# Locality-sensitive attention with two dense stages: GpSimd makes the projection weights, the first head's codes use two banks and two DMA queues, and the first dense product waits for its own inputs

## The chip, the cores and the metric

One core of one Trainium2 chip. The metric is the device time of one execution in microseconds (us). The kernel before took 597.73 us, the median of 3 runs (597.56 to 599.26).

## What is computed

Three stages in fp32, batch 2, 768 positions, 16 heads in all of size 64, model width 512.

```python
# attention, per batch and head; proj is 64 x 6
q_bits, k_bits = (q @ proj > 0), (k @ proj > 0)
mask = bucket(q_bits)[:, None] == bucket(k_bits)[None, :]
scores = where(mask, q @ k.T / 8, -1e9)
x = softmax(scores) @ v
# channel mixing; x_prev is x moved by one position
xk, xr = mu_k * x + (1 - mu_k) * x_prev, mu_r * x + (1 - mu_r) * x_prev
y = sigmoid(xr @ w_r) * (maximum(xk @ w_k, 0) ** 2 @ w_v)
# spatial gating
h = maximum(y @ w_in, 0); u, g = split(h)
out = (u * (w_spatial @ normalise(g) + b_spatial)) @ w_out
```

## The kernel before

Every engine has one program, written out by hand, and semaphores tie them together. Products of fp32 data are made of three TensorE products: each operand is split into a high part, rounded to the float32r type, and a low part (what is left).

**Attention** goes head by head (16) and tile by tile (six tiles of 128 queries against 768 keys, `TILES` = 96 in all). One pass of the main loop `s` on each engine is one tile:
- SP (`load`, `place`, L270 to L290) loads q and k of a head as 64 + 64 rows of `raw`, and once they are split it copies the parts into the operands `xq`, `xk`, `yq`, `yk` by six DMAs of 192 KB (`place`). Rows 64 to 127 of xq and xk carry the codes of the buckets, so that the mask comes out of the score product itself.
- TensorE (PE): `bit_products` (L469) multiplies the split q and k by the projection weights `z_w` into the bank `m_ps`; `code_product` (L483) turns 24 rows of bits into codes, two halves one after the other through the same bank; `score_tile` (L488), `turn_pair` (transposes, L502) and `values` (L514) follow.
- ACT (`threshold`, `key_codes`, `query_codes`, L645 to L661) takes the sign of the bits, makes the codes of keys and queries out of `m_ps`, and then the exponentials (`exponential`, L663) and the high parts of the turned tiles.
- VectorE (DVE) finds the row extremes (`row_minimum`), the low parts and the sums; GpSimd (POOL) splits q, k and v of the next heads (`split_qk`, `split_v`), scales the outputs into `x_t` and splits the weights.

For head 0 the split is DVE's (L805 to L810, semaphore `first_split`). DVE also builds `z_w` (L812 to L827): a memset, a product of the 6 columns of proj with a sign per row, four copies into place for the high parts and four differences for the low parts. PE waits for all of the constants and for this set-up (L528, L529) ahead of its first product; so does POOL (L411), ahead of the split of head 1.

**Between attention and channel mixing** eight mixing steps make the split inputs `xm_hi`, `xm_lo` of the first of four slices (ACT `mixing_step` L692, DVE `mixing_step` L876); step i ends with `mixed` = i + 1. The first five are spread over the last passes of the main loop.

**Channel mixing** (PE, L560 to L586) runs four times, once per slice: eight groups of 12 matmuls with w_k into the eight banks, four groups with w_r, and four groups of 24 with w_v. The first group waits for `r_done` (L564), then for each `mixed` in turn; the fifth waits for `x2_done` (L567), which DVE raises after its mixing steps, and in later passes after its four products `x_t` (L925). ACT makes relu and square of each group, DVE the square again and the low part `k2_lo` (`square`, `k_lo`), and both then do the mixing steps of the next slice. POOL meanwhile splits w_v (8 pairs of operations) and w_in (4 pairs), behind the last head's output (L431 to L437).

```python
            act.sem_inc(r_done, 1)                 # L725, behind all mixing steps

            act.wait_ge(x_ready, ALL_X)            # L727
```

Of the kernel before, what the change touches and what calls it, by code (L numbers as in the profile page):

```python
# [40 lines left out]
def build(nc, q_t, k_t, v, proj, mu_k, mu_r, w_k, w_v, w_r, w_in, w_sp_t, b_sp, w_out, consts, out, B):  # L41
# [3 lines left out]
    n_bits = proj.shape[1]  # L45
# [11 lines left out]
    with ExitStack() as ctx:  # L57
# [72 lines left out]
        proj_raw = at("proj_raw", [P, n_bits], F32)  # L130
        proj_signed = at("proj_signed", [P, n_bits], F32)
# [54 lines left out]
        const_loaded = sem("const_loaded")  # L186
        mu_loaded = sem("mu_loaded")
# [63 lines left out]
        CONST_LOADS = 4 * 16  # L251
# [17 lines left out]
        def _(sp):  # L269
# [6 lines left out]

            def place(h):
# [3 lines left out]
                done, before = (first_split, 0) if h == 0 else (splits, SPLITS * (h - 1))  # L281
# [31 lines left out]
            load(1)  # L313
            load_v(0)
            load_v(1)
            place(0)
            load(2)
# [40 lines left out]
        def _(pool):  # L358
# [51 lines left out]

            pool.wait_ge(set_up, SET_UP)  # L411
            split_qk(1)
# [55 lines left out]
        def _(pe):  # L468
            def bit_products(h):  # L469

                b = h % 2
                if h == 0:
                    pe.wait_ge(first_split, SPLITS)
                else:
                    pe.wait_ge(splits, SPLITS * h)
# [12 lines left out]
            def score_tile(g):  # L488
# [150 lines left out]
        def _(act):  # L639
            act.dma_start(proj_raw[0:D, :], proj).then_inc(const_loaded, 16)  # L640
            act.dma_start(proj_raw[D:P, :], proj).then_inc(const_loaded, 16)
# [55 lines left out]

            act.wait_ge(set_up, SET_UP)
            threshold(0)
            for c in range(2):  # L700
                key_codes(0, c)
                query_codes(0, c)
            for s in range(TILES + TO_VALUES):
# [4 lines left out]
                if s < TILES:  # L708
                    exponential(s)
                if h + 1 < n_heads:  # L710
# [307 lines left out]
```

## Time and profile before

| | |
|---|---|
| median of 3 runs | 597.73 us |
| the profiled execution | 597.7 us |
| its span, first to last instruction | 595.9 us |
| mean granted TensorE clock | 0.989 |
| PE busy | 93% of the span |
| DVE, ACT, POOL busy | 61%, 56%, 40% |
| attention, to the last value product | 0 to 266 us |
| channel mixing, first product | 273.6 us |

The profile is of one execution. A row of the timeline gives start, duration, engine, line, operation, what it writes and reads, and in brackets how long the engine was idle ahead of it and what ended that; the chain of waits gives start, duration and the instruction that held up the end.

### The profile page before, as it was taken

How to read it: one execution, taken by the hardware profiler on the slowest of the kernel's cores; microseconds unless marked ns; L12 is line 12 of the kernel's file. 1: busy time of each engine (PE TensorE's matmuls, PEld its weight loads, DVE VectorE, ACT ScalarE, POOL GpSimd, SP SyncE). 2: the span in 40 equal slices, each digit the busy share in tenths (PEclk: the TensorE clock that was granted, in tenths of full speed). 3: DMA queues.
4: the chain of work that ended last, by engine and by line, in shares of the span. 5: the costliest groups of instructions: out<-in, count | busy, mean ns of one | idle time of the engine just before them, and what ended most of it. 6: DMA issues, size and time to landing. Idle time of an engine off the chain costs nothing.

```text
span 595.9 us, 9235 instructions
## 1 busy us (share of the span) xinstructions
PE 556.1 (93%) x3200; PEld 521.7 (88%) x3200; DVE 366.1 (61%) x631; ACT 336.2 (56%) x683; POOL 241.0 (40%) x220
## 2 busy tenths in 40 slices
PE   1799999999999989956999999999999999999997
PEld 1689889988998889846999999999988999889996
DVE  3488888888888888985987354364113454034440
ACT  2699989989998989864536454544202421224212
POOL 3634487766776573227970000000399280000000
PEclk9999999999999999996999999999999999999999
DMA  9969866666666654114000000000331000200002
GB/s 208 262 179 285 154 142 147 147 147 147 147 147 145 148 120 107 27 28 167 2 2 0 0 0 0 0 0 1 99 119 40 0 1 4 102 1 1 1 10 97
DMA packets 34232, 49.66 MB, mean 83 GB/s; under 512 B 16144, under 2 KB 18448, under 8 KB 34192
## 3 DMA queue, kind: packets, MB, share of 16 engines
q1 hardware_dynamic: 33744, 48.96, 32.9%
q8 instruction: 22, 0.36, 0.4%
q10 hardware_dynamic: 448, 0.20, 0.2%
q14 instruction: 18, 0.15, 0.2%
HBM read 23.93 MB, written 3.19 MB: 46 GB/s over the span
## 4 chain that ended last, share of the span: by engine, by line
PE 76%; DVE 9%; ACT 6%; issue 3%; DMA 3%; POOL 1%; SPq 1%; ACTq 0%; POOLq 0%; DVEq 0%
PE st L555 26%; PE turn L555 16%; PE turn L510 6%; PE o_ps L525 6%; PE st L499 6%; PE o_ps L555 6%; PE m_ps L555 6%; PE m_ps L480 3%; DVE turned_lo L839 3%; DVE row_min L833 2%; DMA recip_rows<-recips 2%; ACT prob L670 2%; ACT turned_hi L677 2%; ACT xq L660 1%; DVE wa_hi L864 1%
## 5 line engine op out<-in xcount | busy, mean ns | idle before, releaser
L833 DVE TENSOR_REDUCE row_min<-st 128x1 f32<-128x768 f32 x96 | 91.4, 952 | 32.6 <-PE st L499 32.6
L839 DVE TENSOR_TENSOR turned_lo<-turn,turned_hi 128x384 fp32r<-128x384 f32 x192 | 97.4, 548 | 8.6 <-ACT turned_hi L677 8.3
L677 ACT ACTIVATE turned_hi<-turn 128x384 fp32r<-128x384 f32 x192 | 84.1, 489 | 17.2 <-PE turn L510 16.0
L670 ACT ACTIVATE prob<-st,row_min 128x768 f32<-128x768 f32 x96 | 86.9, 905 | 10.2 <-DVE row_min L833 9.3
L510 PE MATMUL turn<-ident,prob 128*128 128x128 f32 x576 | 81.6, 277 | 3.9 <-DVE turned_lo L839 3.8
L525 PE MATMUL o_ps<-turned_hi,v_pair 128*128 128x384 f32 x192 | 73.7, 384 | 6.4 <-DVE o_sb L848 3.6
L510 PEld LDWEIGHTS turn<-ident,prob 128*128 128x128 f32 x576 | 65.4, 140 | 15.7 <-issue 10.1
L525 PE MATMUL o_ps<-turned_lo,v_pair 128*128 128x384 f32 x192 | 64.5, 336 | 0.0
L426 POOL TENSOR_SCALAR x_hi<-x_t 128x384 fp32r<-128x384 f32 x16 | 9.2, 577 | 128.3 <-PE st L555 116.2
L499 PE MATMUL st<-xk,xq 128*128 128x384 f32 x192 | 50.3, 343 | 2.5 <-ACT xq L660 1.3
L555 PE MATMUL st<-xm_hi,wa_hi 128*128 128x384 f32 x128 | 44.1, 345 | 7.5 <-ACTq L725 7.5
L499 PE MATMUL st<-yk,yq 128*128 128x384 f32 x192 | 49.7, 339 | 0.0
L397 POOL TENSOR_TENSOR x_t<-o_sb,recip_b 64x768 f32<-64x768 f32 x16 | 29.6, 1852 | 45.1 <-DMA recip_b<-recip_rows 44.9
L525 PEld LDWEIGHTS o_ps<-turned_hi,v_pair 128*128 128x128 f32 x192 | 36.3, 189 | 11.3 <-DVE o_sb L848 7.1
L869 DVE SCALAR_TENSOR_TENSOR shifted<-x_t,one_minus_mu,scaled_x 128x384 f32<-128x384 f32 x32 | 24.5, 774 | 32.6 <-ACT scaled_x L685 32.6
L555 PE MATMUL st<-xm_lo,wa_hi 128*128 128x384 f32 x128 | 43.9, 343 | 0.0
L555 PE MATMUL st<-xm_hi,wa_lo 128*128 128x384 f32 x128 | 43.9, 343 | 0.0
L394 POOL TENSOR_TENSOR o_sb<-o_sb,o_moved 64x768 f32<-64x768 f32 x16 | 29.5, 1844 | 35.0 <-DMA o_moved<-o_sb 29.5
L913 DVE TENSOR_TENSOR square<-relu_k 128x384 f32<-128x384 f32 x32 | 24.6, 770 | 30.8 <-ACT relu_k L734 30.3
L499 PEld LDWEIGHTS st<-xk,xq 128*128 128x128 f32 x192 | 35.1, 190 | 3.1 <-issue 1.7
L525 PEld LDWEIGHTS o_ps<-turned_lo,v_pair 128*128 128x128 f32 x192 | 36.3, 189 | 0.0
L499 PEld LDWEIGHTS st<-yk,yq 128*128 128x128 f32 x192 | 35.1, 189 | 0.0
(202 smaller groups left out, 1371.1 us busy)
## 6 DMA issues: line engine op xcount, KB each, us to landing
raw<-in_q_t SPq DMA_DIRECT2D x16, 192.0 KB, 4.7
raw<-in_k_t SPq DMA_DIRECT2D x16, 192.0 KB, 4.7
v_raw<-in_v SPq DMA_DIRECT2D x16, 192.0 KB, 4.8
xk<-part_hi SPq DMA_DIRECT2D x16, 192.0 KB, 3.3
xq<-part_hi SPq DMA_DIRECT2D x16, 192.0 KB, 3.6
yk<-part_hi SPq DMA_DIRECT2D x16, 192.0 KB, 3.8
yq<-part_hi SPq DMA_DIRECT2D x16, 192.0 KB, 4.0
yq<-part_lo SPq DMA_DIRECT2D x16, 192.0 KB, 4.1
```

The source lines that it names most:

```text
L394: pool.tensor_tensor(o_sb[rows, b, :], o_sb[rows, b, :], o_moved[rows, :], ALU.add).then_inc(o_summed, 1)
L397: pool.tensor_tensor(x_t[rows, first:first + 2, c, 1:1 + HALF], o_sb[rows, b, :].rearrange("p (n q) -> p n q", n=2), recip_b[rows, :].rear ...
L499: mm = pe.matmul(st[g % 2][:, c, 0:HALF], lhs[:, rows], rhs[:, c * HALF:(c + 1) * HALF], start=first, stop=not first)
L510: mm = pe.matmul(turn[n][:, t * P:(t + 1) * P], prob[:, (GROUP * g + t) % T, keys], ident[:, :], start=True, stop=True, is_transpose=True)
L525: mm = pe.matmul(o_ps[:, 0:HALF], v_pair[h % 3][:, 2 * i + n, :], rhs[:, u % 3, cols], start=first, stop=last)
L555: mm = pe.matmul(ps, a(k), c(k), start=(k == 0 and n == 0), stop=(k == tiles - 1 and n == 2))
L670: act.activation(prob[:, g % T, :].rearrange("p (c k) -> p c k", c=2), st[g % 2][:, :, 0:HALF], ACT.Exp, scale=-1.0, bias=row_min[:, t:t + ...
L677: act.activation(turned_hi[:, u % 3, n * HALF:(n + 1) * HALF], turn[n][:, 0:HALF], ACT.Copy).then_inc(hi_done, 1)
L833: dve.tensor_reduce(row_min[:, g % T:g % T + 1], st[g % 2][:, :, 0:HALF], AX_XY, ALU.min).then_inc(min_done, 1)
L839: dve.tensor_tensor(turned_lo[:, u % 3, cols], turn[n][:, 0:HALF], turned_hi[:, u % 3, cols].bitcast(F32), ALU.subtract).then_inc(lo_done, 1)
L869: dve.scalar_tensor_tensor(shifted[:, i % 2, :], x_t[:, n_slice(n), i % KT, 0:HALF], one_minus_mu[:, i:i + 1], scaled_x[:, i % 2, :], ALU. ...
L913: dve.tensor_tensor(square[:, g % 2, :], relu_k[:, g % 2, :], relu_k[:, g % 2, :], ALU.mult).then_inc(square_done, 1)
```

## The change

- The host spreads proj over a 128 x 2 x 128 array; ACT's queue loads it as `z_raw` (128 KB), first of three loads in place of four.
- POOL multiplies it by the sign, and splits it into `z_w`: three operations ahead of `split_qk(1)`. DVE's ten operations for it go.
- DVE makes part_lo of head 0 in two halves. PE's `first_bits` multiplies the high parts first and each low half as it comes; it no longer waits for the other constants.
- The two code products of head 0 go to two banks, `m_ps` and `o_ps`. ACT makes the key codes, DVE the query codes, each in the bank that the other is not in.
- Three of the six placements of head 0 are issued by ACT, behind an early activation with Exp; SP issues the other three ahead of `load_v(0)`, and load(2) ahead of `load_v(1)`.
- ACT raises `r_done` behind its last exponential; the waits of ACT and DVE for `x_ready` move from ahead of the first pass of channel mixing to ahead of the mixing steps of the next slice.

```diff
@@ sync
             load(0)
             load(1)
+            place_first()
             load_v(0)
+            load(2)
             load_v(1)
-            place(0)
-            load(2)
+            def place_first():
+                sp.wait_ge(first_split, 2)
+                sp.dma_start(xk[0][0:D, :].bitcast(F32), part_hi[D:P, 0, :].bitcast(F32)).then_inc(placed[0], 16)
+                sp.dma_start(xq[0][0:D, :].bitcast(F32), part_hi[0:D, 0, :].bitcast(F32)).then_inc(placed[0], 16)
+                sp.wait_ge(first_split, 4)
+                sp.dma_start(yq[0][0:D, :].bitcast(F32), part_lo[0:D, 0, :].bitcast(F32)).then_inc(placed[0], 16)
@@ gpsimd
             pool.wait_ge(set_up, SET_UP)
+            pool.wait_ge(z_loaded, 16)
+            pool.tensor_scalar(z_raw[:, :, :], z_raw[:, :, :], sign[:, 0:1], 1.0, ALU.mult, ALU.mult).then_inc(z_ready, 1)
+            pool.wait_ge(z_ready, 1)
+            pool.tensor_scalar(z_w[:, 0, :, :], z_raw[:, :, :], 1.0, 1.0, ALU.mult, ALU.mult).then_inc(z_ready, 1)
+            pool.wait_ge(z_ready, 2)
+            pool.tensor_tensor(z_w[:, 1, :, :], z_raw[:, :, :], z_w[:, 0, :, :].bitcast(F32), ALU.subtract).then_inc(z_ready, 1)
@@ tensor
+            def first_bits():
+                pe.wait_ge(z_ready, 3)
+                pe.wait_ge(first_split, 2)
+                halves_of = [slice(c * HALF, (c + 1) * HALF) for c in range(2)]
+                for c in range(2):
+                    pe.matmul(m_ps[:, 0:HALF], z_w[:, 0, c, :], part_hi[:, 0, halves_of[c]], start=(c == 0), stop=False)
+                    pe.matmul(m_ps[:, 0:HALF], z_w[:, 1, c, :], part_hi[:, 0, halves_of[c]], start=False, stop=False)
+                for c in range(2):
+                    pe.wait_ge(first_split, 3 + c)
+                    mm = pe.matmul(m_ps[:, 0:HALF], z_w[:, 0, c, :], part_lo[:, 0, halves_of[c]], start=False, stop=(c == 1))
+                mm.then_inc(misc_ready, 1)
+            def first_codes_products():
+                pe.wait_ge(const_loaded, CONST_LOADS)
+                pe.wait_ge(set_up, SET_UP + 1)
+                pe.wait_ge(misc_free, 1)
+                pe.matmul(m_ps[:, 0:HALF], pick[:, 0, :], bits[0][:, :], start=True, stop=True).then_inc(misc_ready, 1)
+                pe.matmul(o_ps[:, 0:HALF], pick[:, 1, :], bits[0][:, :], start=True, stop=True).then_inc(misc_ready, 1)
@@ score_tile
                     pe.wait_ge(misc_free, MISC_USES * (h + 1))
+                    if h == 0:
+                        pe.wait_ge(first_codes, 2)
-            pe.wait_ge(const_loaded, CONST_LOADS)
             pe.wait_ge(set_up, SET_UP)
-            bit_products(0)
-            code_product(0, 0)
-            code_product(0, 1)
+            first_bits()
+            first_codes_products()
@@ scalar
-            act.dma_start(proj_raw[0:D, :], proj).then_inc(const_loaded, 16)
-            act.dma_start(proj_raw[D:P, :], proj).then_inc(const_loaded, 16)
+            act.dma_start(z_raw[:, :, :], proj).then_inc(z_loaded, 16)
             act.wait_ge(set_up, SET_UP)
+            act.activation(warm[:, :], below_zero[:, :], ACT.Exp)
+            act.wait_ge(first_split, 2)
+            act.dma_start(yk[0][0:D, :].bitcast(F32), part_hi[D:P, 0, :].bitcast(F32)).then_inc(placed[0], 16)
+            act.dma_start(yq[0][D:P, :].bitcast(F32), part_hi[0:D, 0, :].bitcast(F32)).then_inc(placed[0], 16)
+            act.wait_ge(first_split, 4)
+            act.dma_start(yk[0][D:P, :].bitcast(F32), part_lo[D:P, 0, :].bitcast(F32)).then_inc(placed[0], 16)
             threshold(0)
-            for c in range(2):
-                key_codes(0, c)
-                query_codes(0, c)
+            act.wait_ge(misc_ready, 2)
+            act.activation(xk[0][D:P, 0:HALF], m_ps[0:D, 0:HALF], ACT.Sign, scale=-1.0, bias=code_bias[0:D, 0:1]).then_inc(misc_free, 1)
+            act.wait_ge(misc_ready, 3)
+            act.wait_ge(first_codes, 1)
+            act.activation(xk[0][D:P, HALF:S], o_ps[0:D, 0:HALF], ACT.Sign, scale=-1.0, bias=code_bias[0:D, 0:1]).then_inc(misc_free, 1)
             for s in range(TILES + TO_VALUES):
...
+                if s == TILES - 1:
+                    act.sem_inc(r_done, 1)
...
-            act.sem_inc(r_done, 1)
-            act.wait_ge(x_ready, ALL_X)
@@ channel_mixing of scalar and of vector
                 if not last:
+                    act.wait_ge(x_ready, ALL_X)
                     for i in range(2 * KT + 1):
                         mixing_step(n + 1, i)
@@ vector
-            dve.tensor_tensor(part_lo[:, 0, :], raw[:, 0, :], part_hi[:, 0, :].bitcast(F32), ALU.subtract).then_inc(first_split, 1)
+            for c in range(2):
+                cols = slice(c * HALF, (c + 1) * HALF)
+                dve.tensor_tensor(part_lo[:, 0, cols], raw[:, 0, cols], part_hi[:, 0, cols].bitcast(F32),
+                                  ALU.subtract).then_inc(first_split, 1)
             dve.wait_ge(const_loaded, CONST_LOADS)
             done_setup(dve.tensor_copy(pick[:, :, :], pick_raw[:, :, :]))
+            dve.wait_ge(misc_ready, 3)
+            dve.tensor_scalar(xq[0][D:P, HALF:S], o_ps[D:P, 0:HALF], float(n_bits), BIG, ALU.is_ge, ALU.mult).then_inc(first_codes, 1)
+            dve.wait_ge(misc_free, 2)
+            dve.tensor_scalar(xq[0][D:P, 0:HALF], m_ps[D:P, 0:HALF], float(n_bits), BIG, ALU.is_ge, ALU.mult).then_inc(first_codes, 1)
```

The memset of z_w and L814 to L827 are left out of DVE's program; DVE's wait for `x_ready` moves as ACT's does.

## Rows read from the trace of the kernel before

**Rows 1.** Page, busy time of each engine over the span.

```profile
PE 556.1 (93%) x3200; PEld 521.7 (88%) x3200; DVE 366.1 (61%) x631; ACT 336.2 (56%) x683; POOL 241.0 (40%) x220
```

**Rows 2.** Chain of waits of the opening: start us, us, what held the end up.

```profile
8.95 2.27 PE m_ps L480 x6
...
11.29 1.28 ACT L648
...
13.21 0.51 PE m_ps L486
13.75 0.57 ACT xk L655
...
16.81 1.62 PE st L499 x4
```

**Rows 3.** Timeline of the opening, all engines.

```profile
4.80 0.62 DVE L806 TENSOR_SCALAR raw<-raw,scale 128x768 f32<-128x768 f32 x1 [2.50 <-DMA raw<-in_k_t]
5.45 0.56 DVE L808 CAST part_hi<-raw 128x768 fp32r<-128x768 f32 x1
6.04 0.49 SPq L284 DMA_DIRECT2D xk<-part_hi  x1
...
9.16 0.70 SPq L290 DMA_DIRECT2D yk<-part_lo  x1
...
10.68 0.52 PE L480 MATMUL m_ps<-part_hi,z_w 128*128 128x384 f32 x1
...
12.75 0.51 POOL L382 TENSOR_SCALAR v_pair<-v_raw 128x384 fp32r<-128x384 f32 x1
...
13.35 1.00 POOL L384 TENSOR_TENSOR v_pair<-v_raw,v_pair 128x384 fp32r<-128x384 f32 x1
```

**Rows 4.** Timeline of the seam between attention and channel mixing, all engines.

```profile
265.72 0.34 PE L525 MATMUL o_ps<-turned_lo,v_pair 128*128 128x384 f32 x1
...
267.24 0.55 DVE L874 TENSOR_TENSOR xm_lo<-shifted,xm_hi 128x384 fp32r<-128x384 f32 x1
...
273.33 2.63 DVE L874 TENSOR_TENSOR xm_lo<-shifted,xm_hi 128x384 fp32r<-128x384 f32 x2
...
273.60 0.68 PE L555 MATMUL st<-xm_hi,wa_hi 128*128 128x384 f32 x1 [7.54 <-ACTq L725]
...
275.74 1.28 ACT L734 ACT_TABLE_LOAD   x1 [1.77 <-POOL x_t L399]
```

**Rows 5.** Busy time of each engine (us and instructions) in 45 to 250 us.

```profile
45.00:250.00 205.00, 197.73 (x1252) 181.32 (x1252) 180.98 (x315) 183.47 (x394) 127.54 (x111) 1.00 0.65 146
```

**Rows 6.** DMA issues of 0 to 16 us: KB each, us to landing.

```profile
pick_raw<-in_shape_constants ACTq DMA_DIRECT2D x1, 128.0 KB, 4.2
```

**Rows 7.** Page, DMA issues of the whole span: KB each, us to landing.

```profile
yq<-part_lo SPq DMA_DIRECT2D x16, 192.0 KB, 4.1
```

**Rows 8.** DMA queue of SP in 6 to 14.5 us: packets, MB, share of 16 engines.

```profile
q1 hardware_dynamic: 1194, 2.03, 102.9%
```

**Rows 9.** Chain of waits from the seam on.

```profile
273.60 11.41 PE st L555 x48
...
289.17 2.08 PE o_ps L555 x12
```

**Rows 10.** Busy time of PE, PEld, DVE, ACT, POOL, then the granted clock.

```profile
266.00:266.50 0.50, 0.06 (x1) 0.00 (x0) 0.02 (x1) 0.44 (x1) 0.00 (x0) 0.56 0.00 0
```

**Rows 11.** Timeline of DVE, 291 to 345 us.

```profile
298.76 4.06 DVE L917 TENSOR_TENSOR k_lo<-square,k_hi 128x384 fp32r<-128x384 f32 x2
...
312.51 0.62 DVE L869 SCALAR_TENSOR_TENSOR shifted<-x_t,one_minus_mu,scaled_x 128x384 f32<-128x384 f32 x1 [1.24 <-ACT scaled_x L685]
...
319.94 0.62 DVE L869 SCALAR_TENSOR_TENSOR shifted<-x_t,one_minus_mu,scaled_x 128x384 f32<-128x384 f32 x1 [0.77 <-ACT scaled_x L685]
...
323.03 0.55 DVE L925 TENSOR_TENSOR x_t<-m_ps,r_sb 128x384 f32 x1
```

**Rows 12.** Timeline of POOL, the last of its weight splits.

```profile
307.81 2.58 POOL L428 TENSOR_TENSOR wi_lo<-wi_raw,wi_hi 128x1024 fp32r<-128x1024 f32 x1
```

More of the change, by code:

```diff
@@ L129, in build @@
         pick = at("pick", [P, 2, P], BF16, 2)
-        proj_raw = at("proj_raw", [P, n_bits], F32)
-        proj_signed = at("proj_signed", [P, n_bits], F32)
+        z_raw = at("z_raw", [P, 2, P], F32)
+        warm = at("warm", [P, 1], F32)
         sign = at("sign", [P, 1], F32)
@@ L186, in build @@
         const_loaded = sem("const_loaded")
+        z_loaded = sem("z_loaded")
+        z_ready = sem("z_ready")
+        first_codes = sem("first_codes")
         mu_loaded = sem("mu_loaded")
@@ L249, in build @@
         y_stored = [sem("y_stored0"), sem("y_stored1")]
-        CONST_LOADS = 4 * 16
+        CONST_LOADS = 2 * 16
         SPLITS, MISC_USES, PLACED = 3, 3, 6 * 16
@@ L280, in place @@
                 q_rows, k_rows = slice(0, D), slice(D, P)
-                done, before = (first_split, 0) if h == 0 else (splits, SPLITS * (h - 1))
+                done, before = splits, SPLITS * (h - 1)
                 sp.wait_ge(done, before + 2)
@@ L468, in _ @@
         def _(pe):
+            def first_bits():
[15 more added lines that the diff above has]
+                pe.matmul(o_ps[:, 0:HALF], pick[:, 1, :], bits[0][:, :], start=True, stop=True).then_inc(misc_ready, 1)
             def bit_products(h):
                 b = h % 2
[L472 to L475, printed above, removed]
+                pe.wait_ge(splits, SPLITS * h)
                 need(pe, misc_free, MISC_USES * h)
@@ L801, in _ @@
             done_setup(dve.memset(minus_half[:, :], -0.5))
-            done_setup(dve.memset(z_w[:, :, :, :].bitcast(F32), 0.0))
-            dve.wait_ge(set_up, n_set[0])
+            assert n_set[0] == SET_UP, n_set[0]
+            dve.wait_ge(set_up, SET_UP)
             dve.wait_ge(loaded[0], 32)
@@ L904, in _ @@
             dve.sem_inc(x2_done, 1)
-            dve.wait_ge(x_ready, ALL_X)
             def channel_mixing(n, last=False):
@@ L919, in channel_mixing @@
                 if not last:
+                    dve.wait_ge(x_ready, ALL_X)
                     for i in range(2 * KT + 1):
@@ L973, in _ @@
                                           ALU.subtract).then_inc(g_done, 1)
-SET_UP = 11 + 2 + 8
+SET_UP = 10
 def shape_constants(D, n_bits, T):
@@ L990, in shape_constants, with spread_projection @@
     return c
+def spread_projection(proj, P=128):
+    D, n_bits = proj.shape
+    z = np.zeros((P, 2, P), proj.dtype)
+    for side in range(2):
+        for c in range(2):
+            row = (2 * c + side) * n_bits
+            z[side * D:(side + 1) * D, c, row:row + n_bits] = proj
+    return z
 def kernel(q, k, v, proj, moe_mu_k, moe_mu_r, moe_w_k, moe_w_v, moe_w_r, moe2_w_in, moe2_w_spatial, moe2_b_spatial,
@@ L998 @@
     B, H, S, D = q.shape
-    n_bits = proj.shape[1]
+    n_bits = proj.shape[-1]
     arrays = {
@@ L1014 @@
     out = nc.dram_tensor("out_dram", shape, F32, kind="ExternalOutput").ap()
-    build(nc, *aps, out, B)
+    build(nc, *aps, out, B, n_bits)
     result = run_bass_kernel_spmd(nc, [{f"in_{n}": a for n, a in arrays.items()}], core_ids=[0])
```

21 lines of the change are left out of this document (3 added, 18 removed).

## The prediction

> **What bounds the kernel now.** I read the page's busy shares first: TensorE (PE) is busy 93% of the span [rows 1], so a gain has to come from a place where PE stands still, and there are two large ones, each found in the chain of waits and then read instruction by instruction in the timeline.
>
> The first is the opening. The chain runs from the projection weights, made last on VectorE (DVE), through six bit products that start at 8.95 us, ScalarE's (ACT's) table load at 11.29, the first code product at 13.21 and the codes, to the first score tile at 16.81 [rows 2]. The timeline shows what else lies in that stretch: DVE scales and splits head 0 from 4.80 on, and SyncE's queue (SP) issues the six copies that place head 0 between 6.04 and 9.86, behind six loads [rows 3]. The second is the seam between attention and the dense products. PE's last value product starts at 265.72; PE then waits 7.54 us for ACT's signal, which comes only after all eight mixing steps, and starts at 273.60, while the fourth step's last operation ended at 267.79 and the eighth's at 275.96 [rows 4]. In front of and between them the attention stretch is full: PE busy 197.73 of 205 us, ACT 183.47, DVE 180.98 [rows 5].
>
> **Opening, part by part.** Removed from DVE: one memset, the sign product and eight small operations on z_w, off the path to the bits. Moved to GpSimd (POOL): three operations of 256 elements a row. POOL's rows for 384 elements are 0.51 us with one input and 1.00 with two [rows 3]; two thirds of them, with its fixed part some more, give about 0.40, 0.40 and 0.73, with two hand-overs of 0.1: 1.7 us. Their input is 128 KB instead of 1.5, issued first on ACT's queue at 0.73; the 128 KB of the picks took 4.2 us to land [rows 6], so I put it at 5.2 (at earliest 4.9; the load it competes with ended at 4.8). It shares the engines with head 0's q and k: 128 KB beside 384 delays them by 0.3 to 0.6 us, so DVE starts at 5.2 instead of 4.8. The weights are ready at 5.2 + 0.1 + 1.7 = 7.0, later than part_hi (5.2 + 0.62 + 0.03 + 0.56 = 6.4), and the six products start at 7.1. From there the rows of before repeat: 2.34 us to ACT's start (9.45), no table load now, since the warming Exp takes its 1.28 us while ACT is idle (if that cover failed, 1.3 more), 0.6 for the bits, so the first code product starts at 10.05; 0.54 to ACT, 0.58 for the first key codes. The second product goes into the other bank 0.3 behind, and DVE and ACT swap banks: two rounds of 0.6. The codes are done at 12.2, against 16.7.
>
> But a score tile also needs the six placements. The fifth copy of such a row of six lands 4.1 us after its issue [rows 7]; I take the same for the sixth, which is issued 3.1 us after the first (6.04 to 9.16 [rows 3]): 7.2 us from first issue to last landing. Between 6 and 14.5 us one queue alone held the transfer engines for 102.9% of their time [rows 8]: the engines are the limit, not the issue. With both queues issuing from 6.5, I take the same 7.2: landed at 13.7, first tile at 13.8, and **the opening gives 3.0 us**. The other bound is 12.3, at which the codes are done, if the two queues overlap: 4.5 us. The low one is 2.0, if the sign and split work of POOL and DVE delay each other and the bigger load costs its full 0.6. The Trainium skill, DMA: Bandwidth & Descriptors, section "Issuing engines are not separate DMA queues", speaks against this part: DMAs from different engines interleave on the same 16 engines, and only issue time is saved. By that rule the time is that of my sum; without it 1.5 us less. No run here shows two large streams at once.
>
> Moved past on SP: load_v(0) now stands behind three placements instead of ahead of six, load(2) ahead of load_v(1). POOL wants v of head 0 only after its split of head 1 (before: at 12.75 [rows 3]), and PE needs those values at the sixth tile, over 10 us later: nothing. ACT gets three DMA issues of 0.6 us ahead of the first threshold: 6.45 to 8.3, ready before 9.45. DVE's wait for the second product has only the first row minimum behind it. The clock: a matmul of the opening takes 0.52 us of PE [rows 3] where one at 265.72 takes 0.34 [rows 4]: it runs at 1.2 GHz, not 2.4; starting earlier they stay on it for as long or up to some us longer, in a stretch where ACT's exponentials set the pace. I take 0, within 0.5.
>
> **Seam, part by part.** ACT's signal moves from after its mixing steps to after the last exponential. PE then starts the first group right behind the values (266.1) and takes its four parts as they come; the fourth is ready at 267.8. Four groups of 12 matmuls at 2.08 us [rows 9] end by 274.5. Before, the same 48 took 11.41 us instead of 8.32 [rows 9], since the granted clock had fallen to 1.2 GHz just after 266 (mean 0.56 in that half microsecond [rows 10]), when PE had run in short pieces and then stood still. If it falls again, they end at about 277.4. The fifth group needs DVE's signal after the eighth step: 275.96. So the fifth starts at 276.0 instead of 285.01 [rows 9]: **up to 9.0 us**.
>
> Who is late next? DVE, and the profile shows why: while POOL splits weights, each DVE operation ends some 0.4 us after the POOL operation running beside it. The two k_lo behind 298.76 take 4.06 us [rows 11] where the like takes 0.55 [rows 4]; one operation of POOL takes 2.58 [rows 12]. POOL's splits stand still in time (they wait for the last head's output, which the change leaves), so DVE gets one operation through per POOL operation up to 307.81 + 2.58 = 310.4 [rows 12]. I went through that list: eight squares and eight k_lo, from 276.0 on, end at 294.8 instead of 302.8; the value products can start at 276.0 + 8 x 2.08 = 292.6 and need the eighth k_lo only at 296.2, so no wait. Then come the eight mixing steps of the second pass, two DVE operations each with ACT between: started at 294.8, four of their eight sums fall under POOL's last four pairs of operations, and the fifth sum is the one that ends at 310.4 + 0.4 = 310.8, where before it was the third (the fourth starts at 312.51). From there a step takes 1.86 us (312.51 to 319.94 in four steps [rows 11]). The pass ends with four products x_t, before at 323.03 + 0.55 = 323.6, now two steps earlier: 319.9. PE waits for exactly this ahead of the fifth group of the second pass, which stood at 285.01 + 20 x 2.08 = 326.6 before (four first products, four gates, four value products of double length, four first products of the second pass); it could be there at 276.0 + 20 x 2.08 = 317.6, or 318.1 with a short wait for the fourth step, and goes on at 319.9. **The seam gives 6.6 us**, and a low clock of up to 1.8 us in the first groups is hidden in that wait. Behind it no POOL work is left beside DVE, and every wait goes by PE's own progress. Bounds: 8.7 if DVE keeps up, 2.8 if it loses one whole POOL pair (4.0 us).
>
> The trace shows the blocking by its rows. The Trainium skill, SBUF — State Buffer, "Who interferes with whom", says that a VectorE operation with two SBUF inputs and a GpSimd operation that reads SBUF exclude one another for a whole instruction; by this the list above holds, by a mere sharing of bandwidth DVE would keep up and the seam would give 8.7.
>
> **Sum.** The profiled execution took 597.7 us, span 595.9 and 1.8 around it, the same as the median 597.73. 597.7 - 3.0 - 6.6 = 588.1.
>
> **Rivals.**
> 1. Transfers overlap, or DVE keeps up: 1.5 or 2.1 us more, 586.6 to 584.5 with both. For: no row excludes it; against: 102.9%, and the 4.06 us pair.
> 2. DVE slips under POOL: an operation that just misses a gap costs one step (1.86) or one pair (4.0): 590.0 to 592.1. For: several operations of my list fit with 0.3 us to spare. Against: nothing but the list.
> 3. Slower: the warming Exp brings a table without Sign. Before, the one load at 11.29 [rows 2] was chosen at a Sign and served Exp, Relu and Copy until 275.74 [rows 4]; now Exp chooses. If its table lacked Sign, each of the three Signs per head costs two loads of 1.28: 7.7 us a head, 115 in all; ACT's idle 21.5 of 205 us [rows 5] hides about 20: some 680. It decides from the second such load per head on. Against: the same table held both already.
> 4. Nothing gained: the z weights land late and the seam's DVE list falls back by two pairs: within 1.8 us of before, 596 or more. It needs both.
>
> **How the numbers follow.** Forecast 0.60, rival 1 0.15, rival 2 0.17, rival 3 0.04, rival 4 0.04. The measurement can tell 0.3%, 1.8 us, from no change. Faster by more than that are all but 3 and 4: 0.92; within it 0.04; slower 0.04. The range goes from both bounds of rival 1 to the low bounds of both parts together (597.7 - 2.0 - 2.8 = 592.9): 584.5 to 592.9.
>
> **What would show it.** First tile at 13.8 with its releaser a DMA, not ACT (12.3 and ACT would say that the queues overlap); first bit product near 7.1, released by POOL; no table load at the first Sign. Dense products right behind the last value product; fifth group about 276.0 in old time, 3 less in new; PE idle 1 to 2 us ahead of the second pass's fifth group, released by DVE's x_t. Wrong would be: a PE wait on DMA in heads 1 to 3 from the reordered loads, a wait for k_lo ahead of the first value products, or table loads between Exp and Sign.

## The result and the profile after

The changed kernel takes 590.46 us, the median of 5 runs (588.98 to 594.08), beside 597.56 for the kernel before on the same chip (596.81 to 599.26): a ratio of 0.9882 [0.9851, 0.9913], so 7.1 us less where 9.6 were forecast. The profiled execution is the fastest of the five, 588.98 us, with a span of 587.2.

The page of the kernel after, busy time of each engine, answers to [rows 1]:

```profile
PE 554.3 (94%) x3200; PEld 518.8 (88%) x3200; DVE 367.8 (63%) x624; ACT 334.0 (57%) x682; POOL 244.5 (42%) x223
```

The opening, timeline of all engines of the kernel after:

```profile
3.12 0.48 POOL L423 TENSOR_SCALAR z_raw<-z_raw,sign 128x256 f32<-128x256 f32 x1 [2.29 <-DMA z_raw<-in_proj]
...
4.17 0.72 POOL L427 TENSOR_TENSOR z_w<-z_raw,z_w 128x256 fp32r<-128x256 f32 x1
5.40 0.62 DVE L846 TENSOR_SCALAR raw<-raw,scale 128x768 f32<-128x768 f32 x1 [3.64 <-DMA raw<-in_k_t]
...
6.64 0.49 SPq L282 DMA_DIRECT2D xk<-part_hi  x1
...
6.76 0.66 PE L492 MATMUL m_ps<-part_hi,z_w 128*128 128x384 f32 x1 [6.76 <-DVE part_hi L848]
...
8.17 1.78 ACTq L738 DMA_DIRECT2D yk<-part_lo  x1
...
10.00 0.57 ACT L682 ACTIVATE bits<-m_ps,below_zero 24x384 bf16<-24x384 f32 x1 [6.38 <-PE m_ps L496]
...
12.21 0.57 ACT L744 ACTIVATE xk<-o_ps,code_bias 64x384 fp32r<-64x384 f32 x1 [0.41 <-DVE xq L857]
...
14.07 1.01 PE L536 MATMUL st<-xk,xq 128*128 128x384 f32 x2 [2.56 <-DMA yk<-part_lo]
```

The weights are ready at 4.17 + 0.72 = 4.89, two microseconds before they were expected, and nobody gains by it: the first bit product, at 6.76, waits for DVE's part_hi. ACT, not TensorE, is late for the bits, since its third DMA issue holds its queue for 1.78 us, until 9.95. The codes are done at 12.78, and PE then stands still for a transfer. The first tile is at 14.07, against 16.81 [rows 2]. Its last link in the chain of waits of the kernel after is the transfer's whole length:

```profile
8.17 5.85 DMA yk<-part_lo
14.03 0.04 issue
14.07 1.65 PE st L536 x4
```

The seam, timeline of PE of the kernel after: the last value product, the first dense product, the only wait of the first group, the fifth group (it writes `turn`), then the first and the fifth group of the second pass.

```profile
262.98 0.35 PE L562 MATMUL o_ps<-turned_lo,v_pair 128*128 128x384 f32 x1
263.17 0.34 PE L590 MATMUL st<-xm_hi,wa_hi 128*128 128x384 f32 x1
...
265.12 0.44 PE L590 MATMUL st<-xm_hi,wa_hi 128*128 128x384 f32 x1 [0.22 <-DVE xm_lo L905]
...
271.99 0.33 PE L590 MATMUL turn<-xm_hi,wa_hi 128*128 128x384 f32 x1
...
309.41 0.44 PE L590 MATMUL st<-xm_hi,wa_hi 128*128 128x384 f32 x1 [1.50 <-DVE xm_lo L905]
...
317.62 0.41 PE L590 MATMUL turn<-xm_hi,wa_hi 128*128 128x384 f32 x1 [1.17 <-DVE x_t L956]
```

And of DVE, with the pairs of operations that POOL holds up and the four products that PE waits for at the end:

```profile
270.65 2.66 DVE L905 TENSOR_TENSOR xm_lo<-shifted,xm_hi 128x384 fp32r<-128x384 f32 x2
...
290.40 2.53 DVE L947 TENSOR_TENSOR k_lo<-square,k_hi 128x384 fp32r<-128x384 f32 x2
292.86 4.07 DVE L900 SCALAR_TENSOR_TENSOR shifted<-x_t,one_minus_mu,scaled_x 128x384 f32<-128x384 f32 x2
...
307.00 1.88 DVE L900 SCALAR_TENSOR_TENSOR shifted<-x_t,one_minus_mu,scaled_x 128x384 f32<-128x384 f32 x1 [0.77 <-ACT scaled_x L719]
...
316.93 0.55 DVE L956 TENSOR_TENSOR x_t<-m_ps,r_sb 128x384 f32 x1
```

The last of POOL's weight splits, beside which the sum at 307.00 runs (it is the fifth of the eight sums of the second pass):

```profile
305.91 2.56 POOL L445 TENSOR_TENSOR wi_lo<-wi_raw,wi_hi 128x1024 fp32r<-128x1024 f32 x1
```

The 7.54 us of [rows 4] are gone: the first dense product follows the last value product in 0.2 us. The fifth group of the second pass starts at 317.62, right behind DVE's last x_t (316.93 + 0.55 = 317.48) and after a wait of 1.17 us for it, where the kernel before was there at 326.45. So two waits of the second pass, 1.50 and 1.17 us, take back part of what the seam gave.

For every kernel below the same five points are read from the timeline of its profiled execution. The table gives the first row minimum, then how long three stretches last, and the rest of the span (us); "head 0" is from the first row minimum to that of the seventh tile, "heads 1 to 15" from there to the last row minimum, "seam" from there to the fifth group of the second pass.

| kernel | first row minimum | head 0 | heads 1 to 15 | seam | rest of the span |
|---|---|---|---|---|---|
| before | 18.47 | 12.3 | 222.1 | 73.5 | 269.5 |
| after | 15.75 | 12.9 | 221.8 | 67.2 | 269.6 |
| after_again | 15.95 | 14.0 | 220.8 | 67.1 | 269.5 |
| seam_only | 18.78 | 12.5 | 222.8 | 65.5 | 269.5 |
| opening_only | 15.90 | 13.7 | 223.1 | 71.9 | 269.4 |
| one_queue | 15.75 | 12.9 | 223.2 | 66.7 | 269.5 |
| wi_late | 16.24 | 12.2 | 223.4 | 65.2 | 269.5 |
| first_halves | 15.05 | 12.8 | 221.9 | 67.2 | 269.6 |
| x_ready_kept | 16.14 | 14.0 | 225.7 | 69.9 | 269.6 |
| both | 15.05 | 12.5 | 220.7 | 65.7 | 269.5 |
| no_eps | 16.27 | 14.0 | 219.1 | 67.9 | 269.5 |
| warm_late | 16.09 | 12.5 | 222.4 | 64.2 | 269.5 |
| best | 15.32 | 14.0 | 219.6 | 62.7 | 269.5 |

For the two profiles of before and after: 2.7 earlier at the first row minimum, 0.5 lost in head 0, 0.3 won in the heads behind it, 6.3 won at the seam, 0.1 lost in the rest: 8.7 us of span. The median gives 7.1, as this profile is the fastest execution of its five.

### The profile page after: what moved, and what is told of

It reads as the page before. It is cut to its first block, busy times and chain, and to the rows that moved or that the text cites. A ratio compares the mean times of both kernels' runs of the same rounds, so it can differ in the third digit from the quotient of the medians.

```text
span 587.2 us, 9231 instructions
## 1 busy us (share of the span) xinstructions
PE 554.3 (94%) x3200; PEld 518.8 (88%) x3200; DVE 367.8 (63%) x624; ACT 334.0 (57%) x682; POOL 244.5 (42%) x223
## 4 chain that ended last, share of the span: by engine, by line
PE 65%; DVE 11%; DMA 8%; ACT 6%; issue 6%; SPq 2%; POOL 0%; ACTq 0%; DVEq 0%; POOLq 0%
PE st L590 22%; PE turn L590 14%; DMA recip_rows<-recips 6%; PE st L536 6%; PE turn L547 6%; PE o_ps L562 6%; PE o_ps L590 5%; PE m_ps L590 5%; DVE turned_lo L870 2%; PE m_ps L515 2%; DVE xm_lo L905 2%; ACT prob L704 2%; DVE row_min L864 2%; ACT turned_hi L711 2%; DVE shifted L900 2%
## 5 line engine op out<-in xcount | busy, mean ns | idle before, releaser
L711 ACT ACTIVATE turned_hi<-turn 128x384 fp32r<-128x384 f32 x192 | 84.1, 489 | 17.2 <-PE turn L547 15.1
L547 PEld LDWEIGHTS turn<-ident,prob 128*128 128x128 f32 x576 | 65.2, 140 | 14.0 <-issue 8.0
L562 PEld LDWEIGHTS o_ps<-turned_hi,v_pair 128*128 128x128 f32 x192 | 36.3, 189 | 12.8 <-DVE o_sb L879 10.5
L900 DVE SCALAR_TENSOR_TENSOR shifted<-x_t,one_minus_mu,scaled_x 128x384 f32<-128x384 f32 x32 | 26.8, 846 | 32.1 <-ACT scaled_x L719 32.1
L719 ACT ACTIVATE scaled_x<-x_t,mu 128x384 f32 (+1 forms) x32 | 19.4, 616 | 28.5 <-DVE xm_lo L905 28.5
```

What stands on the lines that cost most here:

```text
L547: mm = pe.matmul(turn[n][:, t * P:(t + 1) * P], prob[:, (GROUP * g + t) % T, keys], ident[:, :], start=True, stop=True, is_transpose=True)
L562: mm = pe.matmul(o_ps[:, 0:HALF], v_pair[h % 3][:, 2 * i + n, :], rhs[:, u % 3, cols], start=first, stop=last)
L711: act.activation(turned_hi[:, u % 3, n * HALF:(n + 1) * HALF], turn[n][:, 0:HALF], ACT.Copy).then_inc(hi_done, 1)
L900: dve.scalar_tensor_tensor(shifted[:, i % 2, :], x_t[:, n_slice(n), i % KT, 0:HALF], one_minus_mu[:, i:i + 1], scaled_x[:, i % 2, :], ALU. ...
```

## The experiments

Theory A is the prediction's: two separate gains, the opening's set by the transfers, the seam's by DVE under POOL. Its rivals: the second queue brings the opening's gain (B), the seam's gain comes from the moved `x_ready` waits and not from `r_done` (C), the parts interact or the attention stretch gives the opening's gain back (D).

**after_again.** The changed kernel once more, beside its parts.

> The changed kernel itself, beside the others on one chip. Theory (3 us from the opening, 6 from the seam, the latter held by DVE): 588.5 to 591 us, 0.988 of before, with the spread of its runs made by where the granted clock falls. If the profile shows a low clock of some us between the last value products and the second group, the time above 589 is that; a rival has the spread in the DMA queues of attention, then the clock would be full throughout and the tiles of the heads later.

589.39 us, median of 6 (586.33 to 591.23), against 596.49 (594.42 to 600.53): ratio 0.9863 [0.9823, 0.9904]. This profile has something that the first one lacks. Three stretches of the opening, windows of all engines (length, busy time of PE, PEld, DVE, ACT, POOL with their instructions, granted clock, DMA share, GB/s):

```profile
19.00:23.00 4.00, 2.21 (x10) 1.58 (x9) 2.73 (x3) 2.79 (x6) 3.29 (x3) 0.99 1.04 271
23.00:26.40 3.40, 3.00 (x12) 2.91 (x13) 1.13 (x3) 2.40 (x5) 1.73 (x2) 0.51 1.03 356
26.50:30.00 3.50, 3.34 (x21) 2.61 (x19) 2.84 (x6) 3.43 (x7) 3.33 (x3) 1.00 1.01 343
```

The same windows of the kernel after:

```profile
19.00:23.00 4.00, 1.86 (x9) 1.22 (x8) 2.83 (x3) 2.99 (x6) 2.84 (x3) 1.00 1.04 265
23.00:26.40 3.40, 2.78 (x19) 2.37 (x19) 2.06 (x4) 3.34 (x8) 2.49 (x3) 1.00 1.02 405
```

In one the granted clock is 0.51 for 3.4 us in the middle of head 0, the lower of the two levels (1.2 GHz), and PE gets 12 instructions done where it does 19 in the other. The stretch of head 0 is 14.0 us against 12.9. What PE did before the fall hardly differs (2.21 and 1.86 of 4 us busy), so the rows don't tell why one fell and the other did not.

Each execution's mean granted clock is on record, too. A low stretch of 3.4 us at half speed takes 0.003 off the mean (an estimate: 1.7 of 587). Of the eleven executions of the changed kernel, here and in the result, three are at 1.000 (586.33 to 591.23 us, mean 588.8), three at 0.997 (588.87 to 590.46, mean 589.8) and five at 0.994 (589.23 to 594.08, mean 590.7). So most of them have one or two such stretches, each with about 1 us more on average, and much scatter beside it; only a profile tells where they lie.

**seam_only.** The kernel before with the seam's part alone:

```diff
+                if s == TILES - 1:
+                    act.sem_inc(r_done, 1)
...
-            act.sem_inc(r_done, 1)
-            act.wait_ge(x_ready, ALL_X)
```

with both waits for `x_ready` moved as in the change.

> The kernel before with ACT's early signal and the moved waits for x_ready alone. Theory: 6 us less than before, 591 to 592.5, ratio 0.990, first score tile still at 16.8, PE idle 1 to 2 us ahead of the fifth group of the second pass, released by DVE's x_t. Rival (the parts need each other): under 4 us or over 8.

590.93 us, median of 7: 0.9897 [0.9861, 0.9934], or 6.1 us less by the ratio (3.9 to 8.3), 5.6 by the medians. The second pass's fifth group waits 1.59 us for x_t here too. But in this profile the seam is 65.5 us long, 1.7 less than in the kernel after. There the fifth sum of the second pass is the one that ends just behind POOL's last split (308.88 and 308.47); here it is the sixth (312.72 and 312.30), so one mixing step fewer is left behind it.

**opening_only.** The change with the seam's part undone.

> The changed kernel with the seam as before: the signal of ACT behind all mixing steps, the waits for x_ready ahead of the first pass. Theory: 2.7 us less than before, 594.5 to 595.5, ratio 0.995, first score tile at 14.1, PE idle 7.5 us at the seam. Rival (the gain of the opening is given back at the loads of the first heads): within 0.5 us of before.

595.65 us, median of 12: 0.9977 [0.9953, 1.0001], or 1.4 us less by the ratio (from 0.1 more to 2.8 less), 0.8 by the medians. The first tile is at 14.21, so 2.6 were there at the start. The timeline of PE at its seam:

```profile
273.15 0.68 PE L590 MATMUL st<-xm_hi,wa_hi 128*128 128x384 f32 x1 [7.54 <-ACTq L767]
```

This is 0.45 us ahead of [rows 4], not 2.6. By the table it lost 1.4 in head 0, where this profile too shows the low clock (23.7 to 27.1), and 0.9 in the heads behind, so that its last row minimum comes at 252.68, hardly ahead of the 252.93 of before. What its span gains, 1.9 us, lies in the seam, 71.9 us instead of 73.5: the low clock that both have there from 266.0 on ends at 276.3 instead of 279.7, and the first 48 matmuls with w_k take 10.01 us instead of the 11.41 of [rows 9]. One profile of each can't say whether the opening brings that.

**one_queue.** The six placements all on SP's queue, none on ACT's:

```diff
+                sp.dma_start(yk[0][0:D, :].bitcast(F32), part_hi[D:P, 0, :].bitcast(F32)).then_inc(placed[0], 16)
+                sp.dma_start(yq[0][D:P, :].bitcast(F32), part_hi[0:D, 0, :].bitcast(F32)).then_inc(placed[0], 16)
+                sp.dma_start(yk[0][D:P, :].bitcast(F32), part_lo[D:P, 0, :].bitcast(F32)).then_inc(placed[0], 16)
```

> The changed kernel with all six placements of head 0 issued by SP, none by ACT. Theory (the engines that carry the transfers are the limit): first score tile at 14.1 to 14.8, since the last issue is 3.1 us behind the first on one queue and the landings follow one another at 0.9 us either way; time within 0.7 us of the changed kernel. Rival (the second queue brings bandwidth): first tile at 15.5 or later, time 1.5 us more.

589.38 us: 0.9865 [0.9828, 0.9902], as after_again. Its timeline of PE:

```profile
10.15 0.48 PE L507 MATMUL m_ps<-bits,pick 128*128 128x384 bf16 x1 [0.75 <-ACT bits L685]
...
14.06 1.01 PE L539 MATMUL st<-xk,xq 128*128 128x384 f32 x2 [3.10 <-DMA yk<-part_lo]
```

With ACT's queue free, ACT takes the bits as soon as PE has them (9.44, behind 9.40; in the kernel after 10.00, behind 9.02), the first code product comes half a microsecond earlier (10.15 against 10.71), and the first tile stays where it is, 14.06, with a longer wait for the same transfer. With two queues it lies at 14.07 to 14.58 in the seven profiles that place whole operands. B falls: the second queue brings nothing.

**first_halves.** The other side of the same question: of head 0's xq and yq only the columns of the first three tiles are placed ahead, the rest by three more DMAs behind, for which PE waits at the fourth tile.

```diff
-                sp.dma_start(xq[0][0:D, :].bitcast(F32), part_hi[0:D, 0, :].bitcast(F32)).then_inc(placed[0], 16)
+                sp.dma_start(xq[0][0:D, 0:HALF].bitcast(F32), part_hi[0:D, 0, 0:HALF].bitcast(F32)).then_inc(placed[0], 16)
...
+                sp.dma_start(xq[0][0:D, HALF:S].bitcast(F32), part_hi[0:D, 0, HALF:S].bitcast(F32)).then_inc(placed_rest, 16)
...
+                if h == 0 and t == PAIRS:
+                    pe.wait_ge(placed_rest, 3 * 16)
```

> The changed kernel with xq and yq of head 0 placed in two halves, only the first halves ahead of the first tile: 864 KB instead of 1152 for it. Theory (the first tile waits for the engines that carry the transfers): first tile 0.9 to 1.4 us earlier, near 12.9, released by DMA or by ACT's last code. Rival (the latency of the last issue decides, not the amount): unchanged at 14.1. Time within 1 us of the changed kernel, since little of the opening reaches the end.

Its timeline of PE:

```profile
13.37 1.01 PE L544 MATMUL st<-xk,xq 128*128 128x384 f32 x2 [1.83 <-DMA yk<-part_lo]
```

A quarter fewer bytes ahead of the first tile bring it 0.7 us forward of the kernel after and 0.9 of after_again; 0.9 to 1.4 had been expected. So the amount of bytes counts in this wait, where the second queue did not; that it alone sets the wait is not shown, as a quarter of the 7.4 us from first issue to last landing would be 1.8. The whole, 590.11 us with 0.9877 [0.9841, 0.9914], can't be told from the change.

**wi_late.** POOL's four pairs of w_in splits wait until the last pass, so that DVE's second-pass mixing steps have no POOL work beside them:

```diff
+            pool.wait_ge(x2_done, (NG - 1) * KT + 1)
```

> The changed kernel with POOL's splits of w_in held back until the last pass of channel mixing (a wait for 13 of x2_done). Theory (DVE under POOL holds the second pass): the two waits of PE in the second pass, 1.5 us for xm_lo and 1.2 us for x_t, are gone, DVE's operations there take 0.6 us instead of 1.4 to 2, and the fifth group of the second pass starts 3 to 4 us earlier, at 314 to 315; time 2.5 to 4 us under the changed kernel. Rival (POOL has nothing to do with it, the chain ACT to DVE is that long): both waits stay, no change.

588.37 us against 598.37: 0.9839 [0.9809, 0.9869]. Its timeline of DVE:

```profile
295.41 1.14 DVE L901 SCALAR_TENSOR_TENSOR shifted<-x_t,one_minus_mu,scaled_x 128x384 f32<-128x384 f32 x2
...
303.90 0.62 DVE L901 SCALAR_TENSOR_TENSOR shifted<-x_t,one_minus_mu,scaled_x 128x384 f32<-128x384 f32 x1 [0.77 <-ACT scaled_x L720]
...
310.69 0.55 DVE L957 TENSOR_TENSOR x_t<-m_ps,r_sb 128x384 f32 x1
```

The pair of sums that took 4.07 us takes 1.14, the last x_t is done at 311.24, and PE waits neither for xm_lo nor for x_t in the second pass. The splits now lie beside DVE's work in the last pass, from 392.93 on, where a k_lo takes 2.75 us beside one, but the rest of the span is as long as in the other kernels (269.5). The expectation missed in size, though: the fifth group of the second pass comes at 317.03, not at 314 to 315, and by the ratios the time is 1.4 us under that of after_again, not 2.5 to 4, with intervals that overlap. The seam is 65.2 us long instead of 67.2. It would be shorter, but for the clock. Windows of all engines around its last value products:

```profile
256.00:260.00 4.00, 1.78 (x12) 1.16 (x10) 3.73 (x7) 2.48 (x6) 2.16 (x2) 1.00 0.24 53
260.00:267.00 7.00, 6.26 (x21) 5.77 (x22) 5.42 (x11) 3.95 (x8) 2.36 (x2) 0.51 0.00 0
```

A mean of 0.51 over 7 us, after 4 us in which PE was busy for 1.78, and this time the fall is not hidden in a later wait, since that wait is gone: the fifth group of the first pass came 23.1 us behind the last row minimum (21.6 in the kernel after).

**x_ready_kept.** The change with the two waits for `x_ready` back ahead of the first pass.

> The changed kernel with the waits of ACT and DVE for x_ready where they were, ahead of the first pass; only ACT's signal is early. Theory (DVE's list from the first square on sets the second pass): ACT's table load starts 1 to 2 us later, the first square too, DVE gets one or two operations fewer through under POOL, and the fifth group of the second pass starts 0 to 2 us later (one step); time 0.5 to 2 us over the changed kernel. Rival: only ACT's signal counts, no change.

593.14 us against 598.37: 0.9906 [0.9871, 0.994], 5.2 us less than before by the medians where the change has 7.1; the intervals overlap. Its timeline of ACT:

```profile
279.74 1.28 ACT L776 ACT_TABLE_LOAD   x1 [1.81 <-POOL x_t L409]
```

and of PE, at the fifth group of the second pass:

```profile
325.75 0.41 PE L590 MATMUL turn<-xm_hi,wa_hi 128*128 128x384 f32 x1 [1.18 <-DVE x_t L957]
```

ACT stands 1.81 us for POOL's last output before it may load its table; the seam is 69.9 long, where the five profiles with the seam of the change have 66.7 to 67.9. In all five the fifth sum ends behind POOL's last split, here it is the fourth (315.16 and 314.74). So by the profiles the moved waits are worth 2 to 3 us of the seam, one mixing step (1.86 us) among them, and `r_done` the rest; C names a real part, not the whole. This profile, the slowest of its six executions, also has the longest attention stretch of all, 225.7 us, at a full clock there. Its groups of DVE operations in 28 to 252 us (busy time, mean ns):

```profile
L896 DVE CAST wa_hi<-wa_raw 128x512 fp32r<-128x512 f32 x12 | 10.8, 898 | 0.0
L886 DVE TENSOR_SCALAR sums_eps<-sums 128x6 f32<-128x6 f32 x15 | 8.5, 567 | 0.0
```

The same groups of after_again, whose stretch took 220.8:

```profile
L895 DVE CAST wa_hi<-wa_raw 128x512 fp32r<-128x512 f32 x12 | 8.7, 724 | 0.0
L885 DVE TENSOR_SCALAR sums_eps<-sums 128x6 f32<-128x6 f32 x15 | 4.8, 321 | 0.0
```

An addition to six numbers per partition takes 567 ns on average in one and 321 in the other. Single ones show what happens, here in the timeline of DVE in the kernel after:

```profile
77.59 1.15 DVE L885 TENSOR_SCALAR sums_eps<-sums 128x6 f32<-128x6 f32 x1
78.77 0.19 DVE L887 RECIPROCAL recips<-sums_eps 128x6 f32<-128x6 f32 x1
...
83.39 1.12 DVE L895 CAST wa_hi<-wa_raw 128x512 fp32r<-128x512 f32 x1
```

and of POOL at the same time:

```profile
76.88 1.83 POOL L383 TENSOR_TENSOR part_lo<-raw,part_hi 128x768 fp32r<-128x768 f32 x1
...
82.38 1.84 POOL L407 TENSOR_TENSOR x_t<-o_sb,recip_b 64x768 f32<-64x768 f32 x1
```

The addition ends at 78.74, just behind POOL's operation (78.71). Whether it lies beside one differs from head to head and run to run. The sum of both groups is 13.5 to 15.1 us in the profiles whose stretch is 220.7 to 221.9 long, with one of 15.7 (after, 221.8), 15.8 to 17.8 in those of 222.1 to 223.4, and 19.3 in that of 225.7: so the stretch varies by some microseconds, and in step with these operations. That they are its cause is not shown by this alone; the next but one experiment takes one of them away.

**both.** wi_late and first_halves together.

> The changed kernel with both of the above, late splits of w_in and the first placements in halves. Theory: the two add, 3 to 5 us under the changed kernel, 584 to 587 us. Rival: attention's own waits take back what the opening gives, so that it equals the late splits alone.

586.38 us: 0.9827 [0.9791, 0.9863]. This is in the range expected, but the interval overlaps with those of the change and of wi_late, so that the gain over either is not shown.

**no_eps.** To try the addition's price, the changed kernel without it: it leaves out the 1e-9 that is added to each softmax sum.

```diff
-                dve.tensor_scalar(sums_eps[:, :], sums[:, h % 2, :], SOFTMAX_EPS, None, ALU.add).then_inc(eps_added, 1)
-                dve.wait_ge(eps_added, h + 1)
-                dve.reciprocal(recips[:, h % 2, :], sums_eps[:, :]).then_inc(recips_done, 1)
+                dve.reciprocal(recips[:, h % 2, :], sums[:, h % 2, :]).then_inc(recips_done, 1)
```

> The changed kernel without the addition of 1e-9 to the sums of the softmax (the reciprocal reads the sums directly; each sum is at least 1). It takes one small DVE operation per head away, 0.16 us alone and over 1 us under POOL. Theory (what the opening gave is lost again, and the spread of the runs is made, where POOL blocks small DVE operations in attention): the stretch from the second head's first row minimum to the last is 1.5 to 4 us shorter than the 220.8 to 223.4 of the runs so far, time 1.5 to 3 us under the changed kernel. Rival (the spread comes from the transfers or the clock): stretch unchanged but for 15 x 0.16 = 2.4 us at most if DVE alone sets it, 0 if PE does.

585.04 us, median of 7, against 597.99: 0.978 [0.9747, 0.9813], an interval wholly below that of after_again. Its median stands 4.4 us under that of after_again and 5.4 under the first one of the change, more than the 1.5 to 3 expected, for sixteen instructions that take 0.16 us each when nothing is beside them (2.6 us in all). The heads 1 to 15 take 219.1 us in its profile, which is the slowest of its seven executions. What is lost in attention on DVE's small operations is thus real time on the path, and by the medians more than their length when nothing is beside them.

**warm_late.** wi_late with 12 matmuls more, whose results nobody reads, in PE's 2.79 us wait ahead of the last values, to keep the clock up:

```diff
+                pe.matmul(st[1][:, 1, 0:HALF], part_hi[:, 0, 0:P], part_hi[:, 0, 0:HALF], start=True, stop=True)
```

> Late splits of w_in, and 12 matmuls whose result nobody reads in PE's wait of 2.8 us ahead of the last head's second half of values. Theory (with DVE's wait gone the low clock of the seam counts in full): no low clock at the seam, against 6.8 us of it in the run with late splits alone; the fifth group of the first pass 21.4 us behind the last row minimum instead of 22.8, time 1 to 2 us less than late splits alone. Rival (the clock falls by its own rhythm or the matmuls delay the values): low clock or no gain.

The same windows as for wi_late:

```profile
256.00:260.00 4.00, 3.09 (x19) 2.65 (x18) 3.96 (x8) 2.16 (x5) 2.70 (x2) 1.00 0.30 52
260.00:267.00 7.00, 6.04 (x34) 5.37 (x35) 6.10 (x13) 4.41 (x10) 1.64 (x2) 1.00 0.00 0
```

The clock stays at 1.00 and PE does 34 instructions in the window where wi_late did 21; the seam is 64.2 long instead of 65.2. The median, 587.88 with 0.9835 [0.9797, 0.9874], is that of wi_late. One profile of each can't say how often the clock falls there (it stayed at 1.00 in the kernel after too, without added matmuls), so neither their effect on the clock nor one on the time is shown.

**best.** wi_late, first_halves and no_eps together (the 1e-9 is left out again).

> Late splits of w_in, first placements in halves, and no addition of 1e-9. Theory: all add, 582.5 to 585.5 us, ratio near 0.977. Rival: the parts overlap, same as the two without the last, 0.983.

582.47 us, median of 6 (577.86 to 582.96), against 597.99: 0.9713 [0.9673, 0.9754]. Its timeline of PE, first tile and the fifth group of the second pass:

```profile
13.64 1.01 PE L545 MATMUL st<-xk,xq 128*128 128x384 f32 x2 [1.93 <-DMA yk<-part_lo]
...
311.62 0.33 PE L599 MATMUL turn<-xm_hi,wa_hi 128*128 128x384 f32 x1
```

Of the versions tried it has the lowest median, 7 us below after_again, at the lower end of what was expected; with the addition kept, it is that of both, 586.38.

## Why the prediction was right or wrong

**The opening up to the first tile: right in its end, wrong in two steps that lay under cover.** The first tile is at 14.07, forecast 13.8, and its releaser is a DMA. The weights landed within 2.4 us of their issue (0.73 to 3.12) and were ready at 4.9, not 7.0, so that the first bit product was released by DVE's part_hi at 6.76, not by POOL near 7.1; the row that I took for it, 4.2 us for 128 KB [rows 6], was that of a transfer issued behind others. And of ACT's three issues I took 0.6 us each, where the third took 1.78, so the bits came at 10.00 instead of 9.45. Both are hidden under the placements, whose length from first issue to last landing was 7.4 us (6.64 to 14.03), forecast 7.2. DVE's start was delayed by 0.60, the upper end of what I had given.

**The two queues.** I took the row of 102.9% [rows 8] against an overlap, and one_queue decides it: 14.06 us with one queue, 14.07 to 14.58 with two. That fewer bytes (first_halves) bring 13.37 fits that. By the rule of the Trainium skill, DMA: Bandwidth & Descriptors, "Issuing engines are not separate DMA queues", only issue time is saved; the runs agree, 14.06 beside 14.07. Even that was not saved here: ACT's own work waited for its third issue.

**What the opening is worth at the end: here a term was mis-sized.** I carried the 3.0 us of the first tile through attention whole, with "The clock [...] I take 0, within 0.5". By the ratios it brought 1.4 us alone (at most 2.8) and 2.0 on top of the seam (0.9897 to 0.9863), by the medians 0.8 and 1.5. In 5 of the 11 profiles with the new opening the clock is at its low level for about 3.4 us between 22.6 and 27.1, in none of the two with the old one. Two are few, and 10 of the 40 executions of the kernel before that ran beside the experiments have a mean clock of 0.985 or 0.986 where its profile has 0.989: this points to a further low stretch somewhere, so it is not shown that the new opening makes the clock fall. Head 0 takes 13.7 to 14.0 us in those five and 12.2 to 12.9 in the other six; over the eleven its mean is 13.2, against 12.4 for the two with the old opening. That is 0.8 us on average, and 2.7 less 0.8 is 1.9. The term was 0.8 on average instead of 0, and in the profiles where the clock falls head 0 is 1.3 us longer than in the others (13.9 and 12.6), beyond the 0.5 that I had allowed. What is left between 1.9 and the measured 0.8 to 2.0 is no more than the scatter of heads 1 to 15 (220.7 to 225.7 with the addition in place), of which no part can be put down to the change.

**The seam: the mechanism was right, and its size to within what was measured.** 6.6 was forecast; alone it gave 6.1 by the ratio and 5.6 by the medians, on top of the opening 6.8 (0.9977 to 0.9863) and 6.3, in the profiles of before and after 6.3. The gate that I named decides: the fifth group of the second pass, forecast for 316.9 in new time, started at 317.62 behind DVE's x_t. The list that leads there was off by 1.1 us in the middle (the eighth k_lo done at 292.93, forecast 291.8), and the fifth sum was the one that ended behind POOL's last split, as forecast (308.88; 307.8 had been forecast, and POOL's last split itself ended 1.1 later than I had it). This is the step on which the size hangs, and it can fall otherwise: with the sixth sum there the seam is 65.5 us long (seam_only), with the fourth 69.9 (x_ready_kept). PE's waits there, 1.50 and 1.17, sum to 2.7 where I had said 1 to 2. The clock did not fall in this profile; in the after_again profile, where it did (258.5 to 261.9), the seam is as long (67.1), since the wait hides it, as I had argued. In wi_late, without that wait, it is not hidden. Two bounds of the prediction were summed loosely: 6.6 less a whole POOL pair of 4.0 is 2.6, not 2.8, and a fifth group at 318.1 would give 8.5 by its own 326.6, not 8.7. Nothing hangs on either.

The rule of the Trainium skill, SBUF — State Buffer, "Who interferes with whom", by which the two engines exclude one another for a whole instruction, is borne out by wi_late: two sums take 1.14 us without POOL beside them and 4.07 with it, and the last x_t comes 6.2 us earlier (311.24 against 317.48). By the same section single-input operations such as tensor_scalar and cast can take the shared port pair too; the trace agrees, with 1.15 us for an addition that takes 0.16 alone.

**The rivals.** 1: transfers did not overlap, DVE did not keep up. 2, DVE slips: the median of 590.46 lies in the band that I gave it (590.0 to 592.1), but not by its mechanism; the five profiles with the seam of the change have DVE at its place in the list, and POOL was later. 3: the warming Exp loaded a table that serves Sign too; the next load is at the Relu, 271.30 in the kernel after. 4: no. So none of them accounts for the 2.5 us between the 9.6 forecast and the 7.1 measured. The first tile does for 0.3 (2.7 where 3.0 was forecast), head 0 with its low clock for some 0.8, the seam for 0.3 to 1.0, and the rest is within the interval of the ratio (5.2 to 8.9 us of gain; in the repetition 5.7 to 10.6).

**Still open:** why the clock falls in head 0 in some executions and not in others with the same program, whether the new opening makes that more frequent, and how much of the opening's gain it costs over many executions; a profile shows one at a time. The small operations in attention are open in their size: no_eps shows that the addition costs time, not how much of the spread it makes.

## What to carry to other kernels

Follow a gain at the start of a kernel to its end: it passes through stretches that have their own clock and their own blocking, and 2.7 us at the first row minimum were 1 to 2 at the end. When a wait is taken away, go down the waiting engine's queue and ask which wait ends last next; here it was DVE under GpSimd's weight splits 50 us further on, and one constant wait that moves those splits to the last pass, where they hold up no product (wi_late), took PE's two waits away; in time it is 1.4 us by the ratios 0.9863 and 0.9839, whose intervals overlap. Look at tiny VectorE operations with an SBUF input that lie beside long GpSimd ones: their mean duration in the groups, against their shortest, shows what they cost.

## What the hardware showed that was not expected

- A signal that stands by itself in an engine's program is given before the operations queued ahead of it have ended. DVE raises `x2_done` behind its last mixing step; PE, which waits for it ahead of the fifth group, started that group at 271.99, right behind its fourth group, while DVE's last two xm_lo (270.65, 2.66 us) ended at 273.31; the trace has the signal itself at 271.3. It does no harm here, since the products that read the last steps wait for `mixed`, which the operations raise themselves. I had forecast 273.0 by the end of the operation.
- An issue of a DMA is not always 0.6 us: on ACT's queue the third took 1.78 while the transfer engines were full, and the engine's next operation stood behind it.
- Six numbers per partition cost 1.15 us on DVE where a GpSimd operation with two inputs is running, and up to 1.74 (94.19 us in x_ready_kept), against 0.16 alone.
